# Last chunk of a feed-forward layer computed turned, its rows turned back later, and the routing product moved ahead

## What was changed

In the last chunk the out-projection swaps its operands: the weights are stationary and the activations move, so the banks hold the output turned (feature x token). ScalarE and VectorE copy them straight to `x2T`, and the logits follow. The 16 transposes are kept, but go from `x2T` back to rows (`rows_back`), one tile of four ahead of the `ranks` matmuls and three behind; ScalarE copies all four to `x2`, and the stores to DRAM follow. The first expert's hidden matmuls are spread otherwise over the waits: four ahead of `logit_parts`, two ahead of `gate_logits`; their first half goes to bank 1. The slot product stands behind two of the second layer's first eight matmuls where it stood behind all eight. The eight low products of the second layer (`out_low`) are cut in two, with `turn_x(1)` between the halves.

```diff
-        LAST_BANKS = (6, 0, 1, 4)
+        LAST_BANKS = (6, 0, 2, 4)
+        ROWS_DONE = 2 * (NC_ - 1) + TPC
...
             def store_rows(c):
-                sp.wait_ge(x2a_ok, 2 * (c + 1))
-                sp.wait_ge(x2v_ok, 2 * (c + 1))
+                sp.wait_ge(x2a_ok, 2 * (c + 1) if c < NC_ - 1 else ROWS_DONE)
+                sp.wait_ge(x2v_ok, 2 * min(c + 1, NC_ - 1))
...
# ScalarE, step(n), f == 0 and c >= 1 (VectorE alike for a in 2, 3, with xtv_ok)
+                    if c == NC_:
+                        act.wait_ge(lt_ps, NC_ - 1)
                     for a in range(2):
-                        act.copy(x2[:, a, :], ps[:, 2 + a, :]).then_inc(x2a_ok, 1)
+                        if c < NC_:
+                            act.copy(x2[:, a, :], ps[:, 2 + a, :]).then_inc(x2a_ok, 1)
+                        else:
+                            act.copy(x2T[:, a, :], ps[:, 2 + a, :]).then_inc(xt_ok, 1)
...
# ScalarE, behind the last step
-            for a in (0, 2):
-                gate_copy(EARLY + a, LAST_BANKS[a])
             act.wait_ge(lt_ps, NC_)
             act.copy(xr[:, 0:CH // 2], ps[:, 5, 0:CH // 2]).then_inc(lt_sb, 1)
...
+            relu(0, 0, 1)
+            act.wait_ge(x2_st, 16 * EARLY)
+            for a in range(TPC):
+                act.wait_ge(gt_ps, EARLY + a + 1)
+                act.copy(x2[:, a, :], ps[:, LAST_BANKS[a], :]).then_inc(x2a_ok, 1)
             act.wait_ge(shifted_ok, 1)
             act.activation(expl[:, :, :], shifted[:, :, :], ACT.Exp).then_inc(expl_ok, 1)
-            relu(0, 0)
             relu(0, 1)
...
# TensorE, project
+                    if n // NF == NC_ - 1:
+                        last = thrice(ps[:, 2 + a, :], (wo_hi[:, u, at], wo_lo[:, u, at]), (g_hi[:, u, :], g_lo[:, u, :]),
+                                      start, stop)
+                        continue
...
# TensorE, behind the last step
-            for a in range(TPC):
-                ...
-                gate_turn(EARLY + a, LAST_BANKS[a])
+            def rows_back(a):
+                transposes(LAST_BANKS[a], lambda k: x2T[:, k, a * P:(a + 1) * P], KD).then_inc(gt_ps, 1)
...
+            pe.wait_ge(xsh_ok, 1)
+            pe.wait_ge(w1l_ok, KD)
+            hidden_high(0, 1, range(2), 1)
+            pe.wait_ge(xsl_ok, 1)
+            pe.wait_ge(xt_ok, 2)
+            pe.wait_ge(xtv_ok, 2)
             for half in range(2):
-                pe.wait_ge(gt_ok, EARLY + half + 1)
-                pe.wait_ge(gtv_ok, half + 1)
                 logit_parts(half * CH // 2, CH // 2, 5 + half)
-            pe.wait_ge(w1l_ok, KD)
-            hidden_high(0, 1, range(2))
+            hidden_high(0, 1, range(2, 3), 1)
             pe.wait_ge(lt_sb, NC_)
             gate_logits((0, 1), 7, EARLY * E)
             pe.wait_ge(ltv_sb, 1)
             gate_logits((2, 3), 7, (EARLY + 2) * E).then_inc(lg_ps, 1)
-            hidden_high(0, 1, range(2, KD))
-            hidden_low(0, 0, 1)
+            hidden_high(0, 1, range(3, KD), 1)
+            hidden_low(0, 0, 1, 1)
+            pe.wait_ge(gf_ok, STEPS)
+            rows_back(0)
             pe.wait_ge(ohb_ok, 1)
             ranks(NT).then_inc(rank_ps, 1)
+            for a in range(1, TPC):
+                rows_back(a)
             hidden_high(1, 1, range(KD))
             hidden_low(0, 1, 1)
...
+            pe.wait_ge(x2a_ok, ROWS_DONE)
             transposes(6, lambda a: hs[:, (KD + a) * P:(KD + a + 1) * P], KD).then_inc(ht_ps, 1)
...
-            out_high(0, range(KD))
+            out_high(0, range(1))
...          # the slot product: 12 matmuls bm x am, then_inc(slot_ps, 1)
+            out_high(0, range(1, KD))
             pe.wait_ge(hh_ok, 1)
             out_high(0, range(KD, KF))
-            out_low(0, 0)
             pe.wait_ge(second_known, 1)
             j = pe.value_load(second_i[0:1, 0:1], min_val=0, max_val=1)
+            out_low(0, 0, range(KF // 2))
             turn_x(1)
+            out_low(0, 0, range(KF // 2, KF))
```

More of the change, by code:

```diff
@@ L209, in attention_gelu_ffn_routed_experts @@
             "shifted_ok", "expl_ok", "ohb_ok", "rank_ps", "onehots_ok", "slot_ps", "meta_ok", "ix_ok", "rt"))
-        gtv_ok, first_ohb, first_rank, first_known, bm0_ok, slot0_ps, ix0_ok, amg_ok, gate_ps = map(sem, (
-            "gtv_ok", "first_ohb", "first_rank", "first_known", "bm0_ok", "slot0_ps", "ix0_ok", "amg_ok",
+        first_ohb, first_rank, first_known, bm0_ok, slot0_ps, ix0_ok, amg_ok, gate_ps = map(sem, (
+            "first_ohb", "first_rank", "first_known", "bm0_ok", "slot0_ps", "ix0_ok", "amg_ok",
             "gate_ps"))
         ktv_sb = sem("ktv_sb")
-        second_known = sem("second_known")
+        second_known, xt_ok, xtv_ok = map(sem, ("second_known", "xt_ok", "xtv_ok"))
         first_ht_ps, first_hh_ok, am_ok, am_rows_ok = map(sem, ("first_ht_ps", "first_hh_ok", "am_ok", "am_rows_ok"))
@@ L704, in step @@
                     act.wait_ge(o_done, c * NF)
-                    if c >= 2:
-                        act.wait_ge(x2_st, 16 * TPC * (c - 1))
-                        act.wait_ge(gt_ps, TPC * (c - 1))
+                    if c == 2:
+                        act.wait_ge(x2_st, 16 * TPC)
+                        act.wait_ge(gt_ps, TPC)
+                    if c == NC_:
+                        act.wait_ge(lt_ps, NC_ - 1)
                     for a in range(2):
-                        act.copy(x2[:, a, :], ps[:, 2 + a, :]).then_inc(x2a_ok, 1)
+                        if c < NC_:
+                            act.copy(x2[:, a, :], ps[:, 2 + a, :]).then_inc(x2a_ok, 1)
+                        else:
+                            act.copy(x2T[:, a, :], ps[:, 2 + a, :]).then_inc(xt_ok, 1)
                 if c == NC_ - 1 and f == TPC // 2 + 1:
@@ L751, in _, with relu @@
                 step(n)
-            for a in (0, 2):
-                gate_copy(EARLY + a, LAST_BANKS[a])
             act.wait_ge(lt_ps, NC_)
             act.copy(xr[:, 0:CH // 2], ps[:, 5, 0:CH // 2]).then_inc(lt_sb, 1)
-            def relu(b, n):
+            def relu(b, n, bank=None):
                 after(act, he_ps, b * 2 + n + 1)
                 after(act, ht_ps, b)
-                act.activation(hs[:, n * HALF:(n + 1) * HALF], ps[:, 2 + n, :], ACT.Relu).then_inc(hs_ok, 1)
+                act.activation(hs[:, n * HALF:(n + 1) * HALF], ps[:, 2 + n if bank is None else bank, :], ACT.Relu).then_inc(hs_ok, 1)
             def hidden_part(b):
@@ L980, in step @@
                     dve.wait_ge(o_done, c * NF)
-                    if c >= 2:
-                        dve.wait_ge(x2_st, 16 * TPC * (c - 1))
-                        dve.wait_ge(gt_ps, TPC * (c - 1))
+                    if c == 2:
+                        dve.wait_ge(x2_st, 16 * TPC)
+                        dve.wait_ge(gt_ps, TPC)
+                    if c == NC_:
+                        dve.wait_ge(lt_ps, NC_ - 1)
                     for a in range(2, 4):
-                        dve.tensor_copy(x2[:, a, :], ps[:, 2 + a, :]).then_inc(x2v_ok, 1)
+                        if c < NC_:
+                            dve.tensor_copy(x2[:, a, :], ps[:, 2 + a, :]).then_inc(x2v_ok, 1)
+                        else:
+                            dve.tensor_copy(x2T[:, a, :], ps[:, 2 + a, :]).then_inc(xtv_ok, 1)
                 if n + 1 < STEPS:
@@ L1083, in _ @@
                 step(n)
[L1084 to L1087, removed]
             dve.tensor_copy(logits2[:, 0:EARLY, :, :], bcast(logits[:, 0:EARLY, :], 2, [P, EARLY, 2, E]))
@@ L1520, in _, with hidden_high @@
                 step(n)
-            for a in range(TPC):
[L1523 to L1528, removed]
-                gate_turn(EARLY + a, LAST_BANKS[a])
-            def hidden_high(n, slot, part):
+            def rows_back(a):
+                transposes(LAST_BANKS[a], lambda k: x2T[:, k, a * P:(a + 1) * P], KD).then_inc(gt_ps, 1)
+            def hidden_high(n, slot, part, bank=None):
+                bank = 2 + n if bank is None else bank
                 at = slice(n * HALF, (n + 1) * HALF)
@@ L1533, in hidden_high, with hidden_low @@
                     for i in range(2):
-                        pe.matmul(ps[:, 2 + n, :], xs_hi[:, a, :], w1s[:, slot, i, a, at], start=a == 0 and i == 0, stop=False)
-            def hidden_low(b, n, slot):
+                        pe.matmul(ps[:, bank, :], xs_hi[:, a, :], w1s[:, slot, i, a, at], start=a == 0 and i == 0, stop=False)
+            def hidden_low(b, n, slot, bank=None):
+                bank = 2 + n if bank is None else bank
                 at = slice(n * HALF, (n + 1) * HALF)
@@ L1540, in hidden_low @@
                 for a in range(KD):
-                    last = pe.matmul(ps[:, 2 + n, :], xs_lo[:, a, :], w1s[:, slot, 0, a, at], start=False, stop=a == KD - 1)
+                    last = pe.matmul(ps[:, bank, :], xs_lo[:, a, :], w1s[:, slot, 0, a, at], start=False, stop=a == KD - 1)
                 last.then_inc(he_ps, 1)
@@ L1563, in out_high, with out_low @@
```

(14 more changed lines are left out.)

## The program it belongs to

```python
def _moe_ref(x, w_in, w_out):            # 1536 x 512, d_ff 2048
    h = x @ w_in
    g = h * (1.0 / (1.0 + np.exp(-1.702 * h)))
    return g @ w_out

def _moe2_ref(x, w_gate, w1, w2):        # 8 experts, top 1, F = 1024
    logits = x @ w_gate
    expert_idx = np.argmax(logits, axis=1)
    probs = softmax(logits); gate_w = probs[np.arange(N), expert_idx]
    for e in range(8):
        mask = expert_idx == e
        out[mask] = gate_w[mask, None] * (np.maximum(x[mask] @ w1[e], 0.0) @ w2[e])
```

## The kernel as it stood

| | us |
|---|---|
| time before, median of 3 runs | 571.1 (568.21 to 571.71) |
| the profiled execution, its own time | 569.81 |
| its span | 568.1 |
| TensorE matmul busy | 536.6 (94%) |
| VectorE busy | 323.7 (57%) |
| ScalarE busy | 291.6 (51%) |
| mean granted TensorE clock | 0.994 |

### One profiled run, no edit

One profiled execution on the slowest core, in us unless ns is written; L12 is line 12 of the kernel. 1 busy time (PEld: TensorE's weight loads), 2 busy tenths in 40 slices (PEclk: granted clock), 3 DMA queues, 4 the chain that ended last, 5 costly groups with the idle time before them and its releaser, 6 DMA issues.

```text
span 568.1 us, 10015 instructions
## 1 busy us (share of the span) xinstructions
PE 536.6 (94%) x3192; PEld 425.2 (75%) x3193; DVE 323.7 (57%) x533; ACT 291.6 (51%) x482; POOL 129.8 (23%) x194
## 2 busy tenths in 40 slices
PE   5698899999999999999999999989999999999994
PEld 4366686888877778878878888667788888888873
DVE  4678866576666666655456666685544221147621
ACT  4588556677777666644534555415444222246420
POOL 5674232132322222100000000013322121124211
PEclk9989999999999999999999999999999999999998
DMA  9979962533434332223424910219826211117300
GB/s 236 155 175 253 259 143 71 140 92 103 108 121 130 89 87 76 74 87 100 148 80 184 308 59 1 75 33 346 326 64 270 78 37 55 37 39 254 120 19 24
DMA packets 88747, 71.79 MB, mean 126 GB/s; under 512 B 34439, under 2 KB 71303, under 8 KB 88712
## 3 DMA queue, kind: packets, MB, share of 16 engines
q1 hardware_dynamic: 85112, 63.21, 38.8%
q0 software_dynamic: 2560, 7.61, 3.9%
q10 hardware_dynamic: 1040, 0.52, 0.3%
HBM read 64.63 MB, written 7.08 MB: 126 GB/s over the span
## 4 chain that ended last, share of the span: by engine, by line
PE 79%; DVE 6%; DMA 4%; SPq 3%; issue 3%; ACT 3%; ACTq 0%; POOL 0%; DVEq 0%; POOLq 0%
PE ps L1246 42%; PE ps L1563 9%; PE ps L1534 8%; PE ps L1240 5%; PE ps L1568 4%; PE ps L1541 4%; DMA over_xlo<-in_moe_w_dram 2%; PE ps L1324 2%; PE ps L1304 2%; PE ps L1313 1%; SPq L320 1%; DMA qst<-in_q_dram 1%; DVE gf L965 1%; SPq L307 1%; DVE sc L883 1%
## 5 line engine op out<-in xcount | busy, mean ns | idle before, releaser
L1246 PE MATMUL ps<-wo_hi,g_hi 128*128 128x512 f32 x192 | 78.4, 408 | 0.0
L1246 PE MATMUL ps<-xhi,wi_hi 128*128 128x512 f32 x192 | 76.4, 398 | 1.1 <-DVE xlo L873 1.1
L1246 PE MATMUL ps<-wo_hi,g_lo 128*128 128x512 f32 x192 | 75.2, 392 | 0.0
L1246 PE MATMUL ps<-xhi,wi_lo 128*128 128x512 f32 x192 | 75.0, 391 | 0.0
L1246 PE MATMUL ps<-wo_lo,g_hi 128*128 128x512 f32 x192 | 74.8, 390 | 0.0
L1246 PE MATMUL ps<-xlo,wi_hi 128*128 128x512 f32 x192 | 74.8, 389 | 0.0
L1534 PE MATMUL ps<-w1s,xs_hi 128*128 (+1 forms) x240 | 61.5, 397 | 2.0 <-issue 1.9
L917 DVE TENSOR_TENSOR wo_lo<-wo,wo_hi 128x512 fp32r<-128x512 f32 x48 | 42.9, 894 | 22.2 <-ACT wo_hi L638 20.9
L965 DVE TENSOR_TENSOR gf<-ps,sig 128x512 f32<-128x512 f32 x48 | 33.2, 691 | 35.5 <-ACT sig L681 35.4
L967 DVE TENSOR_TENSOR g_lo<-gf,g_hi 128x512 fp32r<-128x512 f32 x48 | 34.1, 711 | 32.9 <-ACT g_hi L689 32.9
L1534 PEld LDWEIGHTS ps<-w1s,xs_hi 128*128 128x128 f32 x240 | 43.8, 188 | 11.7 <-issue 3.3
(11 more groups left out here) (215 smaller groups left out, 967.6 us busy)
## 6 DMA issues: line engine op xcount, KB each, us to landing
wi<-in_moe_w_in_dram SPq DMA_DIRECT2D x48, 256.0 KB, 3.5
wo<-in_moe_w_out_dram SPq DMA_DIRECT2D x48, 256.0 KB, 2.8
over_xhi<-in_moe_w_dram SPq DMA_DIRECT2D x10, 1024.0 KB, 6.4
over_xlo<-in_moe_w_dram SPq DMA_DIRECT2D x20, 512.0 KB, 6.4
vwin<-in_v_dram SPq DMA_DIRECT2D x20, 192.0 KB, 4.0
qst<-in_q_dram SPq DMA_DIRECT2D x12, 256.0 KB, 5.4
vst<-in_v_dram SPq DMA_DIRECT2D x6, 512.0 KB, 7.4
x_rows<-x SPq DMA_DIRECT2D x12, 256.0 KB, 3.3
```

What stands on the lines that cost most here:

```text
L1246: last = pe.matmul(dst, lhs[x], rhs[y], start=start and i == 0, stop=stop and i == 2)
```

## On the chip

The edit saved 0.54% of the run time.

The changed kernel took 567.12 us in the median (566.0 to 568.47, 17 runs), the kernel before beside it 570.53 us (568.21 to 573.9, 17 runs). The medians differ by 3.4 us. The ratio, 0.9946 with a 95% interval of 0.9932 to 0.9960, is taken over all executions and gives 3.1 us less, between 2.3 and 3.9; this is the figure used from here on. The forecast was 568.7 us, 2.4 us less than the 571.1 us that it started from. The profiled execution took 566.56 us with a span of 564.8 us.

A forecast was written before the change was run, and what follows sets the result against it. TensorE, busy 94% of the span, was taken as the bound; about 1.3 us from the first two idle stretches and some 1.1 us at the second block gave 571.1 - 2.4 = 568.7 us, 8 in 10 between 565.5 and 571.3.

The forecast's parts named there:

- No matmul is taken away: Between last chunk and second block, matmul count stays the same; only TensorE idle time, 3.1 us in all, can be won.
- The first two idle stretches: TensorE idle 1.0 us among copies, transposes and logits, and 0.5 us behind; almost to zero, winning about 1.3 us.
- the 2.4 of the sum: Total forecast gain: about 1.3 us from the first two idle stretches plus some 1.1 us at the second block.
- Logits 2 us earlier: Before the second block: logits some 2 us earlier, slot product about 372 for 374.15, gather 2 us earlier, rows near 377.
- Four low products cover the 0.93 us wait: At the second block, four low products cover the wait for the gathered rows' copy and its start; some 1.1 us won there.
- The late stores: Last rows' stores begin 8 us later, at about 368; landing some 4 us late would delay gather and give 573 us.
- The blocks keep the lead: Beyond the second block's start, metadata and next expert's loads come earlier by about the same, and the lead stays.

## Afterwards

### Why the prediction came out nearly right

The forecast was 2.4 us less, 568.7 us for 571.1. The main cause of the measured 3.1 us (567.12 us against 570.53, ratio 0.9946, 0.9932 to 0.9960) is an earlier routing chain: logits, choice of experts, slot product, gather. In the traces the second block's first hidden matmul starts 2.19 us earlier behind the last chunk (20.07 us for 22.26), and the gather that it waits for 2.29 us earlier (15.12 for 17.41). This much is shown, and it is the forecast's mechanism. Point by point:

- **"No matmul is taken away, so the gain is idle time."** The number is 3192 on both sides. Idle time was the wrong thing to add up, though. Filling one of the waits alone, 0.8 us, by setting four independent matmuls ahead of the last transposes left the time as it was (ratio 1.0004, 0.9987 to 1.0021): the wait for the experts' choice grew from 0.28 to 0.75 us.
- **"The first two idle stretches fall almost to zero, 1.3 us."** This missed: 1.5 us became 1.1 (0.55 + 0.56). From the last chunk to the second block TensorE's idle time fell by 1.47 us (3.16 to 1.69), not by the 2.4 of the sum. The second block came 2.19 us earlier nonetheless, as the busy time of the same matmuls was 0.72 us shorter (19.10 to 18.38), which the sum had at nothing; why it was shorter is not shown. That 2.4 and 2.19 lie so close is in part luck: one term came out too large and another was missing.
- **"Logits 2 us earlier, slot product at 372, gather 2 us earlier, landing in 3.3 us as before."** Right: the choice 2.1 us earlier, the product at 371.71, the gather 2.3 us earlier, 3.36 us to its use.
- **"Four low products cover the 0.93 us wait."** They cover it, but that was not worth its idle time: with the eight low products whole ahead of the transposes, the second block started only 0.13 us later. TensorE would otherwise have waited for the gather; it still did so for 0.58 us in the changed kernel, where the forecast had it arrive with the rows.
- **The two halves need each other,** which the forecast did not say. With the turned chunk alone the second block came 0.75 us earlier and the time was 1.4 us less (0.9976, 0.9961 to 0.9991), as the product's operand lay ready from 372.18 us while the product stood in TensorE's order until 374.00. With the product moved and the low products cut, but the chunk not turned, it was 0.30 us and the time not measurably less (0.9989, 0.9970 to 1.0007), as TensorE then waited 0.73 us for the operand. Together they give 2.19, not 1.05.
- **"The late stores leave only 1 us before the gather."** The risk was sized rightly and did not come true: they landed by an estimated 372.2 us, 0.8 us before the index was ready and 1.5 before the gather was issued, and the gather followed its index by 0.76 us as it had before (0.75).
- **"The blocks keep the lead" and nothing is added beyond them.** By size this is open. The forecast held 2.4 us, which lies in the measured interval of 2.3 to 3.9; the chain gives 2.2 in the traces, so the rest is anything from nearly nothing to 1.7 us, 0.9 by the centre. The lead that grew downstream by 0.96 us in the first pair of traces is no part of it: a second trace of the kernel before needed 185.98 us from the second block on, the changed kernel 186.11.

One candidate for the rest is TensorE's clock. In one execution with the turned chunk alone, where TensorE had been busy for 0.66 of 2.02 us before the second block (its gap around that block's transposes), the granted clock was 0.50 (1.2 GHz) from 382 to 384 us, and twelve matmuls took 4.80 us for 3.16. Seven spare matmuls in that gap, with the second block where it was, made the kernel before 1.3 us faster (ratio 0.9978, 0.9958 to 0.9999). The change fills the same gap with useful matmuls. The Trainium skill, "TensorE: Matmul & The Clock Gate", Part 1, says that the activity gate lets through half or all of the pulses; the 0.50 and 1.00 of these stretches agree. It also says that the slow matmuls at a kernel's start differ in number from run to run; behind this gap, too, other executions show 1.00.

That the clock has a share is supported in part and not shown. How often the clock falls there in the kernel before is not known: neither of its two traces has it. If the gap cost clock, kernels that fill it should gain more time than their chain gives. With the gap filled the gain was 3.1 us for a chain of 2.19 (the whole change), 0.6 for 0.30 (the moved product and the cut low products alone) and 1.3 for nothing (the spare matmuls). With the gap open it was 2.0 for 2.06 (the changed kernel with the low products whole) and nothing for 0.41 (the filled wait alone), but also 1.4 for 0.75 (the turned chunk alone). Each of these has an interval of about 0.8 us or more to either side, so they lean to the clock and do not prove it. The mean granted clock of an execution does not decide it either, as what it varies by lies elsewhere: from 20 to 40 us it was 0.83 in the changed kernel's trace, 0.91 and 1.00 in the two of the kernel before.

### What to carry to other kernels

Where TensorE waits on a chain that another engine computes, its idle time summed up is a poor forecast: find the result that releases the next stage, move the small product that makes it to the first place where its operand is ready, and make the operand earlier in the same change, since here either alone gave less than its share (0.75 and 0.30 us for 2.19). Work that stands ready for a wait fills it without gain where the chain sets the time: four matmuls in a wait of 0.77 us gained nothing that the time shows. A short gap may also be followed by a stretch at the lower clock, as in one trace here, at 1.6 us; other traces with the gap do not show it, so more than one trace is needed to see it.

### What the runs showed that was not expected

A stretch of 2.02 us in which TensorE was busy for 0.66 us was followed by 1.2 GHz up to about 385 us, 1.6 us lost, in the one trace of the turned chunk alone. Both traces of the kernel before have the same gap, 0.66 us busy in the last 2.0 us before the second block, and show a granted clock of 1.00 behind it. Useless matmuls made a kernel faster, by 1.3 us with an interval that just leaves out zero. And what one execution met at the fourth block was worth 0.9 us: a semaphore wait of 0.20 us was followed by a loop turn of 0.68 us; neither stood in the other trace of the same kernel. From that trace alone the 0.9 us would have been put down to the change.
